# Relayed waits of TensorE all at one place, and a copy of ScalarE in two operations

## What was changed

Every relayed wait has place 1 (before: 0, 1, 2 in turn). In the second MLP the high part of the next tile's forms is made in two operations: forms 1 to 3, which come straight from the load, in step 2 of the tile, and forms 4 to 7, which wait for their sums, in step 3. VectorE's low part, one operation in step 3, waits for both.

```diff
-    RELAY_AT = {q: (n + 1, n % 3) for n, q in enumerate(RELAYS)}
+    RELAY_AT = {q: (n + 1, 1) for n, q in enumerate(RELAYS)}
...
+        xf_hi_part = sem("xf_hi_part")
...
+                def hi_of_form_part(t, part):
+                    n = N[t]
+                    if part == 0:
+                        act.wait_ge(form_landed, 16 * (t + 1))
+                        act.wait_ge(p_done[3], STEPS * (t - 1))
+                    else:
+                        act.wait_ge(form_sum, 3 * (t + 1))
+                    slots, done = ((slice(0, 3), xf_hi_part), (slice(3, 7), xf_hi_ready))[part]
+                    nc.scalar.activation(xf_hi[:, t % 2, slots, 0:n], form[:, slots.start + 1:slots.stop + 1, 0:n],
+                                         ACT.Copy).then_inc(done, 1)
...
                 def second_mlp(q):
                     t, s = q // STEPS, q % STEPS
-                    if s == 2 and t + 1 < T1 + T2:
-                        hi_of_form(t + 1)
+                    if s >= 2 and T1 < t < T1 + T2 - 1:
+                        hi_of_form_part(t + 1, s - 2)
...
                 def lo_of_form(t):
                     n = N[t]
+                    if t >= T1 + 2:
+                        dve.wait_ge(xf_hi_part, t - T1 - 1)
                     dve.wait_ge(xf_hi_ready, t + 1)
```

## The program it belongs to

```python
def _attn_ref(q, k, v, tau):
    qn = q / (np.linalg.norm(q, axis=1, keepdims=True) + 1e-06)
    kn = k / (np.linalg.norm(k, axis=1, keepdims=True) + 1e-06)
    s = kn.transpose(0, 2, 1) @ qn / tau
    s = s - s.max(-1, keepdims=True)
    a = np.exp(s)
    a /= a.sum(-1, keepdims=True) + 1e-09
    return (v @ a).astype(np.float32)

def _moe_ref(x, w_in, w_out):        # x: 6016 x 256, w_in: 256 x 2048, w_out: 2048 x 256
    h = x @ w_in
    g = h * np.cos(h)
    return (g @ w_out).astype(np.float32)

def _moe2_ref(x, w_in, w_out):
    h = x @ w_in
    g = h * (1.0 / (1.0 + np.exp(-h)))
    return (g @ w_out).astype(np.float32)
```

## The kernel as it stood

| | before |
|---|---|
| time, median of 3 runs | 1060.02 us (1058.98 to 1062.06) |
| the profiled execution's own time | 1059.82 us |
| its span | 1057.7 us |
| mean granted TensorE clock | 0.996 |
| TensorE (PE) busy | 1033.3 us, 98% |
| weight loads (PEld) busy | 1021.8 us, 97% |
| VectorE (DVE) busy | 943.9 us, 89% |
| ScalarE (ACT) busy | 800.6 us, 76% |
| GpSimd (POOL) busy | 34.5 us, 3% |
| PE busy from 125 to 560 us, the first MLP | 431.99 of 435 us |
| PE busy from 600 to 1000 us, in the second MLP | 399.61 of 400 us |

### Profiler output for the unedited kernel

One profiled execution on the slowest core, in us unless ns is written; L12 is line 12 of the kernel. 1 busy time (PEld: TensorE's weight loads), 2 busy tenths in 40 slices (PEclk: granted clock), 3 DMA queues, 4 the chain that ended last, 5 costly groups with the idle time before them and its releaser, 6 DMA issues. The chain is left out here.

```text
span 1057.7 us, 20831 instructions
## 1 busy us (share of the span) xinstructions
PE 1033.3 (98%) x8574; PEld 1021.8 (97%) x8574; DVE 943.9 (89%) x1031; ACT 800.6 (76%) x865; POOL 34.5 (3%) x52
## 2 busy tenths in 40 slices
PE   9999799999999999999999899999999999999998
PEld 8978799999999999999998899999999999999998
DVE  7979799999999999998887599999999999999986
ACT  7877768778787788787786576886887787787764
POOL 0056000000000000000000000000000000000000
PEclk9999999999999999999999999999999999999999
DMA  8830010330330321304138201101101101101000
GB/s 280 279 102 20 1 56 12 120 130 1 130 128 4 130 75 57 130 19 162 50 131 318 110 1 42 30 11 41 39 3 41 41 1 42 41 1 36 21 21 16
DMA packets 17516, 76.01 MB, mean 72 GB/s; under 512 B 1808, under 2 KB 4880, under 8 KB 15376
## 3 DMA queue, kind: packets, MB, share of 16 engines
q1 hardware_dynamic: 17424, 74.72, 20.1%
HBM read 47.71 MB, written 27.00 MB: 71 GB/s over the span
## 5 line engine op out<-in xcount | busy, mean ns | idle before, releaser
L1317 PE MATMUL banks<-g_hi,w1out 128*128 128x256 f32 (+1 forms) x736 | 206.7, 281 | 3.8 <-DVE w1out L964 1.9
L1320 PE MATMUL banks<-g_lo,w1out 128*128 128x256 f32 (+1 forms) x736 | 206.8, 281 | 0.3
L1321 PE MATMUL banks<-g_hi,w1out 128*128 128x256 f32 (+1 forms) x736 | 206.3, 280 | 0.0
L1317 PE MATMUL banks<-g_hi,o2w 128*128 128x256 f32 (+1 forms) x672 | 188.2, 280 | 3.7 <-DVE g_lo L1075 2.2
L1317 PE MATMUL banks<-xf_hi,h2w 128*128 128x256 f32 (+1 forms) x672 | 188.3, 280 | 2.4 <-ACT s_part L604 1.7
L1320 PE MATMUL banks<-g_lo,o2w 128*128 128x256 f32 (+1 forms) x672 | 188.3, 280 | 0.4
L1320 PE MATMUL banks<-xf_lo,h2w 128*128 128x256 f32 (+1 forms) x672 | 188.2, 280 | 0.0
L1321 PE MATMUL banks<-xf_hi,h2w 128*128 128x256 f32 (+1 forms) x672 | 188.2, 280 | 0.0
L1321 PE MATMUL banks<-g_hi,o2w 128*128 128x256 f32 (+1 forms) x672 | 187.8, 279 | 0.0
L1317 PE MATMUL banks<-xf_hi,h1w 128*128 128x256 f32 (+1 forms) x638 | 179.5, 281 | 5.1 <-DVE work L1031 1.9
L1320 PE MATMUL banks<-xf_lo,h1w 128*128 128x256 f32 (+1 forms) x638 | 178.2, 279 | 0.0
(11 more groups left out here) (156 smaller groups left out, 2323.5 us busy)
## 6 DMA issues: line engine op xcount, KB each, us to landing
w_scr<-w_split SPq DMA_DIRECT2D x8, 1792.0 KB, 8.8
qk_raw<-qk SPq DMA_DIRECT2D x23, 512.0 KB, 4.6
h2w<-w_scr SPq DMA_DIRECT2D x4, 1792.0 KB, 7.1
o2w<-w_scr SPq DMA_DIRECT2D x4, 1792.0 KB, 8.6
form<-v_tiles SPq DMA_DIRECT2D x11, 512.0 KB, 4.8
x_scr<-xo SPq DMA_DIRECT2D x11, 512.0 KB, 2.9
form<-x_scr SPq DMA_DIRECT2D x11, 512.0 KB, 4.1
y_tiles<-xo SPq DMA_DIRECT2D x11, 512.0 KB, 5.0
```

The costliest lines, as they stand in the source:

```text
L1317: nc.tensor.matmul(out, w_hi, m_hi, start=start, stop=False, skip_group_check=True)
L1320: nc.tensor.matmul(out, w_hi, m_lo, start=False, stop=False, skip_group_check=True)
L1321: return nc.tensor.matmul(out, w_lo, m_hi, start=False, stop=stop, skip_group_check=True)
```

## A guess before measuring

From 600 us on TensorE was taken to bound the kernel, through its pitch and the relayed waits. 5.3 us fully plus half of 3.5 gave 7 us off, so 1053 us, 8 in 10 between 1046 and 1061.

## Timing with the edit

Change in run time: -0.84%.

Over eight runs each the kernel takes 1051.32 us (1047.77 to 1055.13) after the change and 1059.78 us (1058.74 to 1062.06) before: a ratio of 0.9916, 95% interval 0.9894 to 0.9937. The profiled execution took 1050.57 us with a span of 1048.4 us, against 1059.82 and 1057.7 before.

The account below looks back on a forecast made before the run.

Parts of the forecast that it names:

- That TensorE bounds the kernel and only its pitch and the relayed waits can move the end: From 600 us on TensorE bounds completely; the second MLP's waits cost it almost nothing, leaving pitch and relayed waits.
- The sum: Second MLP: all intervals become 38.82 us, 5.3 us counted fully; first MLP: half of 3.5 us; together 7 us.
- The split copy at zero: x forms' high part on ScalarE, 1.70 us: no pass waits for it, so splitting it was given zero.
- The strongest way to the other side: Second MLP: later copy delays VectorE, TensorE waits, slow pitch returns after every relay; about 1066 us; chance of slower 0.11.

## Review

### Why the prediction was right

**Main cause.** TensorE issues its passes of 256 columns at one of two pitches at the same granted clock: 113.3 or 117.5 ns. Once in every tile, in each MLP, it meets a relayed wait: it waits for a cell that GpSimd writes after product 1 of a step. Where this semaphore wait holds one weight load for a moment (0.02 us in the changed kernel), the pitch is the quick one behind it, for 20 us in the second MLP. Before, only every third wait, those at the second block pair, did this; at the first the load was held 0.37 us, which cost that time, brought the quick pitch back only at times and in the first MLP ended it twice; at the third nothing was held. Now every tile has the short hold: ten four-step intervals of the second MLP take 387.0 us in place of 393.5, eight of the first 327.7 in place of 331.7. With the waits moved alone the kernel took 1049.24 us (ratio 0.9889, interval 0.986 to 0.9917), as good as with the whole change (1051.32 us, 0.9894 to 0.9937). That the hold itself does it, a pair of runs shows: with every wait at the third block pair and its count some 0.1 us too early to hold anything, the kernel took 1069.65 us; with three more one-column memsets, which made it hold a load 0.1 us in each tile, 1054.23 us.

**That TensorE bounds the kernel and only its pitch and the relayed waits can move the end: right for the gain.** The two MLPs gained 10.5 us in the profiled executions, while VectorE's and ScalarE's busy times moved by under 1 us. Of this the shorter holds are some 2.3 us (an estimate: seven holds of 0.37 us are gone, and 13 more of 0.02 to 0.03 us came); the rest is pitch. Other stretches moved the end too, by the granted clock, as the next paragraph says.

**The sum: right in its terms, both somewhat low, and near the total partly by luck.** The prediction took the intervals behind waits of the second place (38.82 us, three times) as what all would become, for 5.3 us; eight of ten became exactly that, and the last two were quicker still (38.2 and 38.3), which makes 6.5. Of the first MLP's two intervals of 42.77 us it counted half, 1.75 us; both went, and the whole term measured 4.0. So the two terms gave 10.5 us where 7 were forecast. Against this stands a handover between the MLPs that took 3.7 us more, at a granted clock of 0.83 against 0.96 from 560 to 600 us, and a beginning 2.4 us shorter, at 1.00 against 0.83 from 95 to 105 us. Nothing in the change points to these clocks: with the waits moved alone the clock from 560 to 600 us was 0.96. The forecast of 1053 us was 1.7 us above the median.

**The split copy at zero: right.** With it alone the kernel took 1060.6 us, ratio 0.9997 (0.9972 to 1.0022). Two operations with a median of 0.84 us took the place of one of 1.70 us, on an engine busy 76% of the time, and VectorE did not wait for them in the second MLP.

**The strongest way to the other side: not met, though part of its picture is in the traces.** It feared that the later copy would delay VectorE, so that TensorE would run into a wait in the quick stretches and fall back after every relay. TensorE does run into a wait there and does fall back, but on ScalarE's copy of product 1, which holds a load 0.01 us in the next tile's first step, and 20 us after the relay in both kernels. The change did not bring this nearer.

**What the prediction did not know.** It had only the correlation between place and pitch. The place as such does nothing: with the wait at the second block pair but its count reached long before, the kernel took 1066.12 us (ratio 1.0039, 1.0013 to 1.0064). The stalls of 2.1 us at the first place were absent there too, so their end alone is not the gain. Nor is the relayed wait the only one that can keep the quick pitch: in the fastest execution of that kernel, the profiled one, the second MLP ran at it throughout (nine intervals of 38.2 us), with a hold of 0.07 us in every tile by ScalarE's copy. My own first theory, that the slow pitch returns wherever the relayed wait holds nothing, was wrong there. But the slow pitch, once there, did stay in two kernels whose waits at the third block pair held nothing: nine intervals of 39.6 us in each.

**Open.** Why there are two pitches, and why the length of a hold matters as it does. In the second MLP holds of 0.02, 0.07, 0.10 and 0.15 us left the pitch quick every time. One of 0.01 us made it slow, for 0.6 us or until the next hold. One of 0.37 us brought the quick one back after only one of the four such waits of the kernel before (two of four with the split alone). That the hold of 0.01 us causes the fall is read from its place in every such tile; no run took it away. The slower executions of the kernel with the count reached long before were not profiled either.

### What to carry to other kernels

Where TensorE is busy 100% of a stretch, count its passes in windows of equal length, or time the same work by a memset or another regular event: a share of 100% hides a pitch that is 4% off. If two pitches show at one clock, look at the weight loads where it changes; a wait that holds one load for 0.02 to 0.15 us, once a tile, may bring the better one back, and it must be placed by the measured arrival of its count, as a count 0.1 us earlier held nothing here and cost 15 us. Look too at what holds a load where the better pitch ends: the table of waits did not list the holds of 0.15 us and less here, and only the spacing of the loads shows them. Check such a tuned wait again after every change of the stream around it.

### What the runs showed of the hardware

- Two pitches for passes of 128x128 weights with 256 columns at a granted clock of 1.00 (2.4 GHz): 113.3 and 117.5 ns, each kept for up to hundreds of microseconds (the quick one from 133 to 587 us in the kernel after, but for moments; the slow one from 620 to 1013 us with eleven cells at the third block pair). In both, the weight load starts with the matmul before its own; the timeline of the kernel before shows it 0.12 us ahead:

```profile
941.25 0.19 PEld L1317 LDWEIGHTS banks<-g_hi,o2w 128*128 128x128 f32 x1
...
941.37 0.28 PE L1317 MATMUL banks<-g_hi,o2w 128*128 128x256 f32 x1
```

- The Trainium skill, page "TensorE: Matmul & The Clock Gate", section "Architectural detail: the array is 16× 32×32, not 1× 128×128", says that TensorE's queue can pull weight loads ahead of matmuls in flight. The trace agrees with the loads 0.12 us ahead. The same page, section "Back-to-back issue gap", says that the spacing of matmuls is set by load and matmul together, with about 81 ns at 128 columns and 131 ns at 512. The 113.3 and 117.5 ns at 256 columns lie between these, but this one shape had two values here, and the measurement decides.
- A relayed count takes about 0.15 us from the start of GpSimd's memset to the start of the held weight load, and each further one-column memset on GpSimd costs 0.033 us.
